# Token weights of a fused attention, feed-forward and mixing kernel: turned by VectorE in squares during the third feed-forward chunk

## The edit

Each row block of the token weights is loaded so that 32 x 32 squares lie where a transpose of squares turns the whole block: four transfers for each of the real and imaginary part, in runs of 32 floats (128 B). In steps 33 to 44 of the feed-forward block (its third chunk) VectorE turns one half block per step (128 x 768, SBUF to SBUF), ScalarE and VectorE split it, and SyncE saves it. TensorE's transposes of these weights are gone, and all 12 mixing steps fetch their block from the scratch. The sums of the first mixing step go to another PSUM bank.

```diff
+    TOK_FIRST = 2 * FT + 1
+    def tok_step(s):
+        n = s - TOK_FIRST
+        return (n // 2, n % 2) if 0 <= n < 2 * ST else None
+    def y_bank(m):
+        return ps_y[m % 2] if m else banks[4]
...
 (SyncE)
             def load_tok(m, slot):
                 if past(m, 2):
-                    sp.wait_ge(tok_turned, 4 * (m - 1))
+                    sp.wait_ge(tok_turned, 2 * (m - 1))
                 for ri, w in enumerate((w_tok_r, w_tok_i)):
-                    sp.dma_start(tok_raw[:, slot, ri], w[bass.ds(m % ST * P, P), :]).then_inc(tok_in[slot], 16)
+                    rows = w[bass.ds(m * P, P), :].rearrange("(ti r) (c sj cc) -> sj r c ti cc", r=SQUARE, sj=P // SQUARE, cc=SQUARE)
+                    for sj in range(P // SQUARE):
+                        sp.dma_start(tok_raw[SQUARE * sj:SQUARE * (sj + 1), slot, ri].rearrange("p (c ti cc) -> p c ti cc", c=ST, cc=SQUARE),
+                                     rows[sj]).then_inc(tok_in[slot], 16)
+            def save_tok(m):
+                sp.wait_ge(tok_lo, 2 * m + 2)
+                sp.dma_start(tok_split[m], tokT[0][:, :, :, :].bitcast(F32).rearrange("p a c n -> p (a c n)")).then_inc(tok_saved, 16)
-            sp.wait_ge(mm1_done, 2 * FT)
-            load_tok(0, 0)
-            load_tok(1, 1)
             for m in range(2 * FT + 2, STEPS):
                 load_w(m, m % 2)
+                if m == 2 * FT + 2:
+                    sp.wait_ge(mm1_done, 2 * FT)
+                    load_tok(0, 0)
+                if m == 2 * FT + 3:
+                    load_tok(1, 1)
+                if tok_step(m - 2) is not None and tok_step(m - 2)[1] and tok_step(m - 2)[0] + 2 < ST:
+                    load_tok(tok_step(m - 2)[0] + 2, tok_step(m - 2)[0] % 2)
+                if tok_step(m - 3) is not None and tok_step(m - 3)[1]:
+                    save_tok(tok_step(m - 3)[0])
...
             def fetch_tok(m, slot):
-                sp.wait_ge(tok_saved[slot], 16 * (ST // 2))
-                sp.wait_ge(y_done, m - 1)
+                if m == 0:
+                    sp.wait_ge(tok_saved, 16 * ST)
+                if m == 1:
+                    sp.wait_ge(mm1_done, STEPS)
+                    sp.wait_ge(mm2_done, STEPS - 2)
+                if m >= 2:
+                    sp.wait_ge(y_done, m - 1)
...
-            for m in range(ST, TT):
+            for m in range(TT):
                 fetch_tok(m, m % 2)
 (ScalarE, at the end of step s)
+                if tok_step(s) is not None:
+                    tok_high(*tok_step(s))
 (TensorE)
-                if s == STEPS - 1:
-                    tok_turn(0, 0, 0)
...
-            tok_turn(0, 0, 1)
...
             def mix_tokens(m, slot, half):
-                if m < ST:
-                    pe.wait_ge(tok_lo, 4 * m + 2 * half + 2)
-                elif half == 0:
-                    pe.wait_ge(tok_back[slot], 16 * ((m - ST) // 2 + 1))
                 if half == 0:
+                    pe.wait_ge(tok_back[slot], 16 * (m // 2 + 1))
...
                     if m == 0:
                         pe.wait_ge(zs_lo, 2 * ST)
-                        pe.wait_ge(x2_done, TT - CT + 1)
+                        pe.wait_ge(h_lo, STEPS - 1)
...
-                if j + 1 < ST:
-                    tok_turn(j + 1, (j + 1) % 2, 0)
...
-                if j + 1 < ST:
-                    tok_turn(j + 1, (j + 1) % 2, 1)
 (VectorE, in step s)
+            def tok_turn(m, ri):
+                if ri == 0:
+                    dve.wait_ge(tok_in[m % 2], 128 * (m // 2 + 1))
+                if m or ri:
+                    dve.wait_ge(tok_lo, 2 * m + ri)
+                dve.transpose(tok_flat[:, :], tok_raw[:, m % 2, ri]).then_inc(tok_turned, 1)
+            def tok_low(m, ri):
+                dve.wait_ge(tok_hi, 2 * m + ri + 1)
+                c = ST * ri
+                dve.tensor_tensor(tokT[0][:, 1, c:c + ST], tok_flat[:, :].rearrange("p (c n) -> p c n", c=ST),
+                                  tokT[0][:, 0, c:c + ST].bitcast(F32), ALU.subtract).then_inc(tok_lo, 1)
...
+                if tok_step(s) is not None:
+                    tok_turn(*tok_step(s))
                 hidden_low(s)
+                if tok_step(s) is not None:
+                    tok_low(*tok_step(s))
```

More of the change, by code:

```diff
@@ L17 @@
 WINDOW = 16
+SQUARE = 32
 GROUP = 4
@@ L127, in longformer_block @@
     tok_raw = at("tok_raw", [P, 2, 2, S], F32, XT + 16384)
+    tok_flat = at("tok_flat", [P, S], F32, XT + 28672)
     ch_raw = at("ch_raw", [P, KD, D], F32, XT + 32768)
@@ L148, in longformer_block @@
     tok_in = [sem(f"tok_in{i}") for i in range(2)]
-    tok_saved, tok_back = [sem(f"tok_saved{i}") for i in range(2)], [sem(f"tok_back{i}") for i in range(2)]
+    tok_saved, tok_back = sem("tok_saved"), [sem(f"tok_back{i}") for i in range(2)]
     stored, stored_last = [sem(f"stored{i}") for i in range(2)], sem("stored_last")
@@ L266, in turn_banks @@
         return (banks[6][:, 0:2 * P], banks[7][:, 0:2 * P]) if m < TURNED else (banks[6][:, 0:2 * P], banks[6][:, 2 * P:4 * P])
-    def tok_bank(m, ri, g):
-        return banks[g] if m else banks[4] if g == 0 else banks[6 - ri]
+    def tok_step(s):
[3 more added lines that the diff above has]
+        return ps_y[m % 2] if m else banks[4]
     def uT_of(m):
@@ L397, in _ @@
             sp.dma_start(ch_raw[:, :, :], ch_v).then_inc(ch_in, 16)
-            def save_tok(m, slot):
-                sp.wait_ge(tok_lo, 4 * m + 4)
-                sp.dma_start(tok_split[m], tokT[slot][:, :, :, :].bitcast(F32).rearrange("p a c n -> p (a c n)")).then_inc(tok_saved[slot], 16)
             def fetch_tok(m, slot):
-                sp.wait_ge(tok_saved[slot], 16 * (ST // 2))
-                sp.wait_ge(y_done, m - 1)
[L408 to L413, removed]
-            for m in range(ST, TT):
+                if m == 0:
[5 more added lines that the diff above has]
+                    sp.wait_ge(y_done, m - 1)
+                sp.dma_start(tokT[slot][:, :, :, :].bitcast(F32).rearrange("p a c n -> p (a c n)"), tok_split[m % ST]).then_inc(tok_back[slot], 16)
+            for m in range(TT):
                 fetch_tok(m, m % 2)
@@ L711, in _, with tok_high @@
                     act.activation(th[:, 0], th_raw[:, :, :], ACT.Copy).then_inc(th_hi, 1)
+            def tok_high(m, ri):
+                act.wait_ge(tok_turned, 2 * m + ri + 1)
+                if past(m, 1) and ri == 0:
+                    act.wait_ge(tok_saved, 16 * m)
+                c = ST * ri
+                act.activation(tokT[0][:, 0, c:c + ST], tok_flat[:, :].rearrange("p (c n) -> p c n", c=ST),
+                               ACT.Copy).then_inc(tok_hi, 1)
             for s in range(FT, STEPS):
@@ L759, in mix_step @@
                     x2T_high(TT - LATE + j)
-                if j + 1 < ST:
-                    tok_high(j + 1, (j + 1) % 2, 0)
                 if j >= 1:
@@ L766, in mix_step @@
                     zs_high(1)
-                if j + 1 < ST:
-                    tok_high(j + 1, (j + 1) % 2, 1)
                 if j < LATE:
                     trig(TT - LATE + j)
-            tok_high(0, 0, 0)
-            tok_high(0, 0, 1)
             act.wait_ge(ch_in, 16)
@@ L959, in x2_turn @@
                 pe.wait_ge(xT_lo, ln_before)
-                if t == TT - CT:
-                    pe.wait_ge(tok_lo, 2)
                 if past(t, 1):
@@ L1064, in _ @@
                 project(s - 1, 1)
[L1066 to L1076, removed]
             for s in range(FT, STEPS):
@@ L1112, in mix_tokens @@
                         pe.wait_ge(zs_lo, 2 * ST + c + 1)
-                    mm = three(ps_y[slot][:, :], lambda a: tokT[slot][:, a, c], lambda b: zs[:, b, c],
+                    mm = three(y_bank(m)[:, :], lambda a: tokT[slot][:, a, c], lambda b: zs[:, b, c],
                                c == 0, c == 2 * ST - 1)
@@ L1412, in _ @@
                     ln_centre(i + CT)
[L1414 to L1420, removed]
             def add_out(m, slot):
@@ L1444, in add_y @@
                     dve.wait_ge(out_done, m - 1)
-                dve.tensor_tensor(u[:, slot], ps_y[slot][:, :], x[:, m, :], ALU.add).then_inc(u_done, 1)
+                dve.tensor_tensor(u[:, slot], y_bank(m)[:, :], x[:, m, :], ALU.add).then_inc(u_done, 1)
             def uT_low(m):
@@ L1462, in mix_step @@
                     x2T_low(TT - LATE + j)
-                if j + 1 < ST:
-                    tok_low(j + 1, (j + 1) % 2, 0)
                 if j >= 1:
@@ L1474, in mix_step @@
                     reduce_angle(TT - LATE + j)
-                if j + 1 < ST:
-                    tok_low(j + 1, (j + 1) % 2, 1)
                 if j == LAST:
@@ L1480, in mix_step @@
                     add_out(j - 1, (j - 1) % 2)
-            tok_low(0, 0, 0)
             take_sums(CHUNKS - 1)
-            tok_low(0, 0, 1)
             for j in range(TT):
```

## What the kernel has to compute

```python
def _moe2_ref(x, w_theta, w_tok_r, w_tok_i, w_ch):
    theta = x @ w_theta
    cos_t, sin_t = (np.cos(theta), np.sin(theta))
    zr = x * cos_t
    zi = x * sin_t
    yr = np.einsum('ts,bsd->btd', w_tok_r, zr)     # w_tok_r, w_tok_i: 768 x 768
    yi = np.einsum('ts,bsd->btd', w_tok_i, zi)
    y = yr + yi
    u = x + y
    return (u + np.maximum(u @ w_ch, 0.0)).astype(np.float32)
```

## Where the time went without the edit

| What the profile shows | Value |
|---|---|
| Time of the profiled execution | 539.14 us |
| Its span | 537.4 us |
| TensorE (PE) busy | 527.4 us, 98% |
| VectorE (DVE), ScalarE (ACT), GpSimd (POOL) busy | 213.0, 201.7, 211.1 us |
| Share of PE in the chain that ended last | 93%, of which L792 (transposes) 4% |
| Granted TensorE clock, all 40 slices | 9 tenths or more |
| One low part of the hidden layer, VectorE, 128 x 512 (L1375) | 691 ns |
| DMA packets | 84083, of these 47880 under 512 B |

### Its profile

The page is one execution under the profiler, slowest core; times in us unless marked ns, Lnnn a source line. Parts: engine busy times, 40 slices in busy tenths (PEclk is TensorE's granted clock), DMA queues, the critical chain, the costliest instruction groups (busy, mean ns, idle before and its releaser), DMA issues.

```text
span 537.4 us, 9296 instructions
## 1 busy us (share of the span) xinstructions
PE 527.4 (98%) x3636; PEld 434.3 (81%) x3636; DVE 213.0 (40%) x573; ACT 201.7 (38%) x414; POOL 211.1 (39%) x186
## 2 busy tenths in 40 slices
PE   7998999999999999999999999999999999999998
PEld 7777877778778788888888888888888888888886
DVE  4788542434541533415153231313454533721212
ACT  2767545445534353424342525332333322500000
POOL 3125824534238657565646738361311121000000
PEclk9999999999999999999999999999999999999999
DMA  9889996321242322222263222212444426634511
GB/s 183 163 190 223 197 214 117 90 91 40 79 157 90 107 77 80 80 78 79 79 196 118 78 79 79 78 42 77 177 176 177 177 104 233 231 137 174 193 64 39
DMA packets 84083, 67.76 MB, mean 126 GB/s; under 512 B 47880, under 2 KB 72712, under 8 KB 82312
## 3 DMA queue, kind: packets, MB, share of 16 engines
q1 hardware_dynamic: 82066, 64.26, 41.3%
q0 software_dynamic: 800, 2.62, 1.3%
q10 hardware_dynamic: 1174, 0.29, 0.4%
HBM read 54.13 MB, written 12.58 MB: 124 GB/s over the span
## 4 chain that ended last, share of the span: by engine, by line
PE 93%; DVE 3%; SPq 2%; DMA 1%; issue 1%; POOL 1%; ACT 0%; POOLq 0%; DVEq 0%
PE bank L786 79%; PE bank L792 4%; PE bank L861 3%; PE bank L903 3%; PE bank L879 2%; DVE x L1369 1%; SPq L317 1%; PE bank L827 1%; DMA vwin<-in_v 1%; PE bank L810 1%; POOL vwin L482 1%; PE bank L812 1%; SPq L294 0%; DVE hs L1375 0%; DVE low L1229 0%
## 5 line engine op out<-in xcount | busy, mean ns | idle before, releaser
L786 PE MATMUL bank<-w2s,hs 128*128 128x512 f32 x576 | 144.8, 397 | 0.5 <-DVE hs L1375 0.5
L786 PE MATMUL bank<-xT,w1s 128*128 128x512 f32 (+1 forms) x588 | 139.6, 384 | 0.0
L786 PEld LDWEIGHTS bank<-w2s,hs 128*128 128x128 f32 x576 | 105.5, 188 | 22.9 <-DVE hs L1375 1.0
L786 PEld LDWEIGHTS bank<-xT,w1s 128*128 128x128 f32 x588 | 106.3, 188 | 20.5
L502 POOL TENSOR_TENSOR w1s<-w_raw,w1s 128x512 fp32r<-128x512 f32 x47 | 61.9, 1317 | 136.1 <-ACT w2s L629 135.9
L786 PE MATMUL bank<-zs,tokT 128*128 128x512 f32 x432 | 103.6, 393 | 0.3 <-DVE x L1369 0.3
L786 PEld LDWEIGHTS bank<-zs,tokT 128*128 128x128 f32 x432 | 80.1, 188 | 16.7 <-issue 0.5
L1375 DVE SCALAR_TENSOR_TENSOR hs<-bank,hs 128x512 fp32r<-128x512 f32 x48 | 33.1, 691 | 135.2 <-ACT hs L682 135.2
L682 ACT ACTIVATE hs<-bank 128x512 fp32r<-128x512 f32 x48 | 28.7, 598 | 123.7 <-PE bank L786 123.7
L504 POOL TENSOR_TENSOR w2s<-w_raw,w2s 128x512 fp32r<-128x512 f32 x48 | 63.7, 1327 | 0.0
L520 POOL TENSOR_TENSOR zraw<-x,turn_k 128x512 f32<-128x512 f32 x12 | 15.5, 1291 | 60.8 <-ACT turn_k L655 60.8
(11 more groups left out here) (113 smaller groups left out, 542.0 us busy)
## 6 DMA issues: line engine op xcount, KB each, us to landing
w_raw<-in_moe_w_ch SPq DMA_DIRECT2D x96, 256.0 KB, 3.0
tok_split<-tokT SPq DMA_DIRECT2D x6, 1536.0 KB, 5.1
tokT<-tok_split SPq DMA_DIRECT2D x6, 1536.0 KB, 6.6
qk_nat<-in_k SPq DMA_DIRECT2D x16, 192.0 KB, 3.8
qk_nat<-in_q SPq DMA_DIRECT2D x16, 192.0 KB, 4.6
vwin<-in_v SPq DMA_DIRECT2D x15, 176.0 KB
out<-y_out POOLq DMA_DIRECT2D x10, 256.0 KB, 2.9
tok_raw<-in_moe_w_tok_r SPq DMA_DIRECT2D x6, 384.0 KB, 3.2
```

Of the source, the lines that this page charges most:

```text
L786: mm = pe.matmul(dst, lhs(a), rhs(b), start=first and i == 0, stop=last and i == 2)
```

## Expected

TensorE was taken to bound the kernel, so what leaves it leaves the time: 7.85 us of transposes plus a 0.76 us wait, 8.6 us in sum, giving 532.0 us, range 530.6 to 536.0 us.

## On the chip

The kernel now needs 1.8% more time.

The kernel after took 550.14 us (median of 4 runs, 549.54 to 551.15), beside 540.02 us for the kernel before: a ratio of 1.018, 95% interval 1.0152 to 1.0207. It is slower by about 10 us where 8 us less was forecast.

The account below looks back on a forecast made before the run.

Parts of the forecast that it names:

- TensorE's saving: Token weights: 72 transposes leave TensorE, each occupying it for 0.109 us, 7.85 us in all.
- The wait of 0.76 us for the accumulators: First mixing step: TensorE's wait for VectorE's sums at 377.38 us should vanish, 0.76 us.
- New work on VectorE and ScalarE: VectorE gets twelve turns and twelve subtractions of 768 columns, about 1 us each, 2 us in a 6.5 us step.
- The 128 B pieces: Token weight loads: 6,144 pieces a block at about 750 per us, about 8 us a block, with two steps available.
- The losing case of the forecast: Pieces cost twice that; VectorE waits for squares, 4 to 7 us for each of five blocks; near 555 us; slower: 0.08.
- What is added lies on engines with room: Steps with the new work: the engines taking it have spare time, VectorE's step being a third filled.
- the fetches as a step ahead: Mixing steps: fetches land in 6.6 us, under one mixing step, and are issued a step ahead.

## Review

### Why the prediction was wrong

**The main cause.** The kernel is slower by 10 us because the loads of the next 32 x 32 squares stand in SyncE's program, which issues every transfer in order, in front of a weight load and a save that ScalarE needs at once. These loads first wait until VectorE has turned the second half of the block that still fills their buffer, and that turn waits for the save before; SyncE stood 7.6 to 9.6 us for that in each of three rounds. Then come eight issues, some 5.6 us; only then go the weight load and the save out, and the save alone frees the only split buffer. This loop from save to save took 16.9 to 19.1 us, where TensorE needs about 12.5 us for the two steps of a block, and twice the backlog reached TensorE, as waits of 14.5 us in all for the transposed tokens of the rotation angles (`x2T`). With SyncE's order alone changed, each load of squares two steps later and so behind the save and a weight load, the waits fell to 2.4 us and the kernel took 537.06 us, against 540.59 us before the change and 550.14 us with it.

The move changes neither the issues nor the pattern of the order. At each such place now stand the squares of one block earlier, whose buffer is free, and they are issued while the save is in flight, with a weight load ahead of them. Two other kernels show that it is the issue time inside the loop that costs. Two issues of 0.8 us in all, behind the same wait for the turn, gave 535.15 us. With the save put ahead of the squares but both weight loads left behind them, SyncE did not wait in front of the squares, yet the kernel took 547.84 us: the loop then ran through the weight loads, for which ScalarE waited 16.9 us.

| What was changed in the kernel after | Issue time a block, us | TensorE's wait for x2T, us | Time, us | Ratio to before |
|---|---|---|---|---|
| nothing | 5.5 to 6.8 | 14.5 | 550.14 | 1.018 |
| save ahead of the squares, weights behind | 8.2 to 8.8 | 5.5 | 547.84 | 1.013 |
| 128 B pieces in 4 transfers a block | 3.6 | 7.6 | 546.35 | 1.0098 |
| 3 KB pieces in 8 transfers a block | 3.6 to 4.6 | 6.9 | 543.18 | 1.0053 |
| 3 KB pieces in 2 transfers a block | 0.8 | 2.2 | 535.15 | 0.9893 |
| squares two steps later, behind save and weights | 6.9 to 9.5 | 2.4 | 537.06 | 0.9938 |

The issue times are those of the blocks loaded inside the loop, from the first issue to the end of the last; in the second row 3.2 us of waits for the hidden layer come on top of the 5.5 us.

**TensorE's saving: right.** The forecast took 72 transposes at 0.109 us, 7.85 us. Sixty of them stood in the mixing block, 6.5 us; the mixing block went from 159.1 to 152.8 us. The wait of 0.76 us for the accumulators at its start is gone too: the chain runs through TensorE without a break there.

**New work on VectorE and ScalarE: affordable.** The forecast gave a turn and a subtraction about 1 us each. The turn of 768 columns takes 0.97 us, the subtraction 1.43 us. As load on the two engines they are affordable, since the kernel of 537.06 us has all of them, and TensorE's waits for the hidden layer are 0.3 us there, as before. As links of the loop they count: the turn and two splits stand between one save and the next.

**The 128 B pieces: priced too high, wrongly feared.** The forecast put the risk in the pieces, at about 8 us a block. In the kernel after 4,694 of them took 58.3% of the sixteen DMA engines' time over 6.5 us, which makes about 5 us for the 6,144 of a block (an estimate from these numbers). The losing case of the forecast, 555 us, had VectorE wait for squares; the trace shows no such wait, and that the measured 550.14 us lie near it is chance. Once out of the loop, no cost of the pieces is clear of noise: the third chunk took 111.7 us with 128 B pieces in eight transfers and 111.5 us with 3 KB pieces in two, the kernels 537.06 and 535.15 us, and their ratios to the kernel before, 0.9938 (0.9918 to 0.9957) and 0.9893 (0.9859 to 0.9927), overlap. The Trainium skill, in DMA: Bandwidth & Descriptors, section Why small descriptors are slow (HBM only), gives every small piece a fixed cost; no run here shows it setting the time.

**The step that failed.** "What is added lies on engines with room" counted VectorE, ScalarE and the DMA engines, and not SyncE, whose program for the third chunk had grown from 4 loads of token weights to 48 and six saves, in the order shown in the diff. The forecast also read the fetches as a step ahead, which is right, and never asked the same of the saves: a save had become the condition for the next split, because one buffer now holds all six blocks in turn, where the kernel before alternated two. It put this path at nothing; it measured 16.9 to 19.1 us a block, against the 12.5 us of TensorE.

**From a late transfer to TensorE.** ScalarE works its program in order, so a split that waits for a save holds up copies that wait for nothing. In the profile the copy of the transposed tokens starts 0.74 us after the start of such a split, which had waited 3.49 us, itself after a weight copy that had waited 7.73 us. The Trainium skill, in TensorE: Matmul & The Clock Gate, section Architectural detail: the array is 16× 32×32, not 1× 128×128, calls ScalarE's queue strict FIFO; the trace agrees.

**The account.** The third chunk is 16.6 us longer. Of these 14.5 us are waits, and 3.7 us come from the lowered clock: the 12 matmuls of the rotation angles behind each of the two waits took 4.86 and 4.57 us instead of 2.88 us. Twelve transposes and the accumulator wait give back 2.1 us. That makes 16.1 us, within half a microsecond.

**What stays open.** With the order mended, the gain is 3.5 us and not 8.6 us. In its profiled execution the chunk is still 1.2 us longer than before, and the part ahead of the change 2.2 us longer. That part has the same program in all kernels timed here and ended between 267.8 us (the kernel before) and 271.0 us in their seven profiled executions; with one of them for each kernel, whether this is chance is not shown. In the chunk the loop is still a little too long: three saves follow the one before them after 13.1 to 13.5 us, beside TensorE's 12.5 us, and the 2.4 us of waits come behind splits that stood 5.2 and 4.4 us for a save. A save, 6.7 to 7.0 us there, is half of that loop. The last save of each of the six kernels with the change, behind which nothing was issued while it was in flight, landed after 5.1 to 5.3 us (the saves before: 5.1 us at the median); those with weight loads or squares issued behind them took 5.8 to 8.5 us, with long pieces as with short ones. That these transfers delay the save is thus likely, and was not tried. Nor was a second split buffer; the layout shows no room for one in the third chunk.

### What to carry to other kernels

Count the engine that issues transfers as an engine: write down for each transfer what the engine has to wait for first, how long the issue occupies it, and what stands behind it in its order. A load for two steps ahead, whose buffer comes free only inside a loop, should not stand between two transfers of that loop; placed behind the save and a weight load, where its wait is already over, it cost little here (the third chunk took 111.7 us, beside 110.5 us before), and VectorE did not wait for squares. When work leaves a pair of buffers for a single one, follow the loop from its release to its release, issues included, and compare it with the time of one round; shares of busy time (37% for ScalarE, 42% for VectorE here) say nothing of it.

### What was not expected of the hardware

An issue on SyncE has no fixed length. One transfer of 32 rows took 0.42 us with rows of 3 KB and 0.66 us with 24 pieces of 128 B in each row; 128 rows of 12 such pieces took 0.72 us for the real and 1.0 us for the imaginary part (all medians). With the squares straight behind a save of 1.5 MB, their second to fourth issue took 1.4 to 1.8 us, so that a block's eight grew from 5.6 to 8.3 us.

VectorE's subtraction of two operands in SBUF and GpSimd's work hold each other up: the one that starts second takes longer. Two rows of VectorE in the kernel after, the first started 0.14 us after a GpSimd product (302.66 to 303.94 us), the second with GpSimd idle:

```profile
302.80 1.97 DVE L1367 TENSOR_TENSOR tokT<-tok_flat,tokT 128x768 fp32r<-128x768 f32 x1 [3.80 <-ACT tokT L736]
...
321.92 0.96 DVE L1367 TENSOR_TENSOR tokT<-tok_flat,tokT 128x768 fp32r<-128x768 f32 x1 [12.26 <-ACT tokT L736]
```

GpSimd's weight subtraction, of the same size throughout, in the same kernel:

```profile
284.32 1.30 POOL L519 TENSOR_TENSOR w1s<-w_raw,w1s 128x512 fp32r<-128x512 f32 x1 [0.55 <-ACT w2s L646]
285.57 2.01 POOL L521 TENSOR_TENSOR w2s<-w_raw,w2s 128x512 fp32r<-128x512 f32 x1
```

The first of these was there before VectorE's subtraction (285.00 to 286.43 us), which took 1.43 us; the second begins inside that subtraction and takes 2.01 us instead of 1.29 us. All 12 such subtractions fit this: 0.96 us where VectorE was first or alone, 1.1 to 2.0 us where GpSimd was at work when they started. The Trainium skill, in SBUF — State Buffer, section Who interferes with whom, says that a VectorE instruction with two SBUF inputs contends with a GpSimd instruction that reads SBUF; the trace agrees, with these numbers.

After TensorE had been idle for 6.87 us the granted clock of the next 4.5 us was 0.55, on the mean of the stretch near the lower of its two levels (1.2 of 2.4 GHz), and a wait of 6.9 us cost 2 us more.
